# TensorE's order of the feed-forward chunks: up, up, down, down instead of up, down

### What is the reference?

```python
def _moe_ref(x, U, V, w_ch1, w_ch2):
    xt = x.transpose(0, 2, 1)
    h = xt @ U @ V
    u = x + h.transpose(0, 2, 1)
    ch = np.maximum(u @ w_ch1, 0.0) @ w_ch2     # inner width 2048
    return (u + ch).astype(np.float32)
```

### What does the change do?

TensorE's calls of `hidden` and `output` get another order. At chunk 0 of a block it issues `hidden` of chunk 1 as before; at odd chunks it issues no `hidden`; at even chunks from 2 on it issues `hidden` of that chunk and of the next. So its order in a block is h0 h1 o0 o1, h2 h3 o2 o3, and so on (h0 still behind the last `output` of the block before). ScalarE and VectorE call `ffn_order` with the default and keep h1 (0) h2 (1) h3 (2), where a number stands for that chunk's side jobs, routing stage and gate step. TensorE's own side jobs and routing matmuls stay at their chunk index, just ahead of that `output`.

```diff
-        def ffn_order(hidden, output, side, early=lambda stage: None, first_done=lambda: None, gate=lambda k: None):
+        def ffn_order(hidden, output, side, early=lambda stage: None, first_done=lambda: None, gate=lambda k: None,
+                      ahead=lambda f: (f + 1,)):
...
             hidden(0, 0)
             for b in range(NBLK):
                 for f in range(NFC):
-                    if f + 1 < NFC:
-                        hidden(b, f + 1)
+                    for chunk in ahead(f):
+                        if chunk < NFC:
+                            hidden(b, chunk)
                     for job in side_jobs(b, f):
                         side(job, n)
                         n += 1
...
-            ffn_order(hidden, output, side, early)
+            ffn_order(hidden, output, side, early, ahead=lambda f: () if f % 2 else (f + 1,) if f == 0 else (f, f + 1))
```

### What did one profiled run look like?

One profiled execution on the slowest core, in us unless ns is written; L12 is line 12 of the kernel. 1 busy time (PEld: TensorE's weight loads), 2 busy tenths in 40 slices (PEclk: granted clock), 3 DMA queues, 4 the chain that ended last, 5 costly groups with the idle time before them and its releaser, 6 DMA issues.

```text
span 837.2 us, 19414 instructions
## 1 busy us (share of the span) xinstructions
PE 816.2 (97%) x7695; PEld 752.1 (90%) x7695; DVE 410.2 (49%) x777; ACT 334.6 (40%) x791; POOL 253.2 (30%) x277
## 2 busy tenths in 40 slices
PE   7999999999999999999999999999999999999994
PEld 6899899799999899789988998999899999999994
DVE  4677777521145425524543763562484624515430
ACT  4677777411036316413622551462222523414320
POOL 4977788886000000000000000008632123114212
PEclk9999999999999999999999999999999999999998
DMA  6544442247532101101210220622521532511102
GB/s 167 137 134 135 113 113 78 68 126 51 1 76 64 38 38 54 48 13 52 65 35 38 51 64 1 212 66 78 194 75 50 187 108 95 178 40 56 56 14 73
DMA packets 36190, 67.90 MB, mean 81 GB/s; under 512 B 11400, under 2 KB 11528, under 8 KB 36136
## 3 DMA queue, kind: packets, MB, share of 16 engines
q1 hardware_dynamic: 26168, 44.90, 20.9%
q10 hardware_dynamic: 6512, 11.64, 4.8%
q0 software_dynamic: 3456, 10.62, 4.3%
HBM read 57.71 MB, written 9.45 MB: 80 GB/s over the span
## 4 chain that ended last, share of the span: by engine, by line
PE 93%; POOL 2%; issue 1%; ACT 1%; DVE 1%; POOLq 0%; DVEq 0%; ACTq 0%
PE bank L1724 24%; PE bank L1726 24%; PE bank L1725 24%; PE bank L1664 4%; PE bank L1634 4%; PE bank L1609 4%; PE bank L1619 1%; PE bank L1875 1%; PE bank L1771 1%; PE bank L1887 1%; PE bank L1597 1%; PE bank L1800 1%; PE bank L1650 1%; PE bank L1578 1%; PE bank L1795 1%
## 5 line engine op out<-in xcount | busy, mean ns | idle before, releaser
L1164 DVE SCALAR_TENSOR_TENSOR hid_lo<-bank,hid_hi 128x384 fp32r<-128x384 f32 x96 | 53.5, 558 | 212.8 <-ACT hid_hi L990 212.7
L1726 PE MATMUL bank<-uT_hi,W 128*128 128x384 f32 x384 | 129.6, 337 | 0.0
L1724 PE MATMUL bank<-uT_hi,W 128*128 128x384 f32 x384 | 129.4, 337 | 0.0
L1725 PE MATMUL bank<-uT_lo,W 128*128 128x384 f32 x384 | 128.9, 336 | 0.0
L990 ACT ACTIVATE hid_hi<-bank 128x384 fp32r<-128x384 f32 x96 | 46.9, 488 | 190.2 <-PE bank L1726 190.1
L1724 PE MATMUL bank<-W,hid_hi 128*128 128x512 f32 x288 | 113.7, 395 | 0.0
L1014 ACT ACTIVATE stage<-stage 128x512 f32<-128x512 f32 x135 | 84.6, 627 | 73.0 <-DVE stage L1195 66.5
L1726 PE MATMUL bank<-W,hid_lo 128*128 128x512 f32 x288 | 113.7, 395 | 0.0
L1725 PE MATMUL bank<-W,hid_hi 128*128 128x512 f32 x288 | 113.4, 394 | 0.0
L1195 DVE TENSOR_TENSOR stage<-rows,stage 128x512 f32<-128x512 f32 x135 | 89.0, 687 | 10.3 <-ACT stage L1014 8.5
L1724 PE MATMUL bank<-xT_hi,W 128*128 128x288 f32 x256 | 76.5, 299 | 0.7 <-DVE stage L1424 0.5
(11 more groups left out here) (280 smaller groups left out, 1577.2 us busy)
## 6 DMA issues: line engine op xcount, KB each, us to landing
raw<-in_moe_w SPq DMA_DIRECT2D x12, 1024.0 KB, 6.4
stage<-gate_rows ACTq DMA_DIRECT2D x38, 256.0 KB, 3.3
stage<-in_moe_w_ch SPq DMA_DIRECT2D x16, 512.0 KB, 4.4
qk_raw<-in_q SPq DMA_DIRECT2D x32, 144.0 KB, 3.6
vv<-in_v SPq DMA_DIRECT2D x32, 144.0 KB, 2.8
x_rows<-rows SPq DMA_DIRECT2D x6, 768.0 KB, 3.3
qk_raw<-in_k SPq DMA_DIRECT2D x30, 144.0 KB, 3.6
rows<-in_moe_w SPq DMA_DIRECT2D x3, 1024.0 KB, 5.5
```

The lines of the kernel that those rows point to most:

```text
L1164: dve.scalar_tensor_tensor(out=hid_lo[:, n % 2], in0=bank[:, HB[n % 2], 0:TOK], scalar=0.0, in1=hid_hi[:, n % 2].bitcast(F32), op0=ALU.max ...
L1724: pe.matmul(dst, lhs_hi, rhs_hi, start=start, stop=False)
L1725: pe.matmul(dst, lhs_hi, rhs_lo, start=False, stop=False)
L1726: return pe.matmul(dst, lhs_lo, rhs_hi, start=False, stop=stop)
```

### How long did it take before?

| | before |
|---|---|
| median of 3 executions (lowest to highest) | 838.6 us (838.14 to 839.01) |
| the profiled execution: its own time, its span | 839.36 us, 837.2 us |
| mean granted TensorE clock, share of full speed | 0.995 |
| TensorE matmul busy (share of the span) | 816.2 us (97%) |
| VectorE, ScalarE, GpSimd busy | 410.2, 334.6, 253.2 us |
| TensorE's share of the chain that ended last | 93% |
| one weight load for an up product, mean (384 of one line) | 188 ns |
| one eviction of an up product, mean | ScalarE 488 ns, VectorE 558 ns (96 each) |
| one gate product, one gate sum, mean | VectorE 687 ns, ScalarE 627 ns (135 each) |

### Faster or slower?

The kernel now needs 2.6% more time.

| | before | changed |
|---|---|---|
| median of 5 executions (lowest to highest) | 838.6 us (838.14 to 839.01) | 860.01 us (858.88 to 864.09) |
| ratio of the times, 95% interval | | 1.0259 (1.0243 to 1.0274) |
| profiled execution: span, mean granted TensorE clock | 837.2 us, 0.995 | 862.3 us, 0.991 |
| feed-forward part, first up to last down product (timeline) | 423.27 us | 446.93 us |

Slower by 21.4 us.

A forecast was written before the change was run, and what follows sets the result against it. TensorE was taken to set the feed-forward time; 22 us of gate-step waits plus 6 us of routing work gave +28 us, with nothing returned later. Forecast 866 us, 856 to 874 in 8 of 10 cases; slower 0.92.

The forecast's parts named there:

- Where the slack went: Feed-forward pairs: the partner's eviction behind a gate step ends at 5.09 us, wanted at 4.19, so 0.90 us short.
- the restart: TensorE starting again after such a wait, with a 188 ns weight load nothing hides; 0.90 us becomes an estimated 1.1.
- Twenty equal waits: Gate steps 1, 3, 5, 7 in blocks 1 to 5: the wait repeats 20 times, 22 us.
- Routing work, 6 us: Routing at odd indices: four stages (pick, count, order, rank) lengthen the loop by some 1.5 us each, 6 us.
- The new order saves TensorE nothing.: Feed-forward part: matmuls follow without a gap where up turns to down, 4.19 us per chunk, so no gain.
- The other side: Pairs pass with less loss, or queues run gate work early enough: about 838 us; same 0.05, faster 0.03.

### Why was the prediction right, and where its sum was off?

The main cause is shown: the changed kernel is 21.4 us slower (860.01 against 838.6 us) because TensorE, having done both up products of a pair of chunks, waits for the second one's eviction (ScalarE writes a finished up product out as `hid_hi`, then VectorE as `hid_lo`), and that eviction stands behind a gate step, three products on VectorE and three sums on ScalarE, in the unchanged order of those two engines. Its trace has 18 such waits, 16.3 us of idle time. With the gate steps of odd index moved behind both evictions, TensorE's order and all work kept, the kernel took 836.42 us, against 838.49 us of the kernel before beside it, and had none of these waits.

**Where the slack went.** The prediction said that before, a round of eviction and gate step takes ScalarE and VectorE 3.81 us, which 4.19 us of TensorE's work per chunk hide, and that the paired order lets TensorE reach the partner's down product 0.90 us too early, 1.1 us with the restart. A plain wait measured 0.81 us of idle time and lengthened a pair's down products from 4.12 us, where nothing waits, to 5.25 us: 1.13 us, so 0.32 us of restart beyond the idle time. Right. In the Trainium skill, "TensorE: Matmul & The Clock Gate", section "Step-by-step: what each phase is for", it says that TensorE may pull weight loads ahead but its matmuls stay in program order, and that no other engine reorders. The trace agrees: in block 1 TensorE had left chunk 3's up product at 253.09, but ScalarE's eviction of it started only at 255.0, with the end of the gate step's last sum, and nothing of TensorE's next up product, whose bank was free, was taken ahead of the waiting down product.

**Twenty equal waits.** The prediction counted the odd gate steps in five blocks and priced each alike, 20 waits of 1.1 us. TensorE's side work at odd chunks (jobs such as `mix` and `odd` that prepare the next block) stands just ahead of the waiting product and fills the wait in part. Rows of the changed kernel's TensorE timeline, the two matmuls of a `mix` job and the wait behind them, at chunk 9 of block 1: 0.35 us where a plain one is 0.81.

```profile
283.48 0.39 PE L1797 MATMUL bank<-z_hi,v_hl 128*128 128x512 f32 x1
283.71 0.40 PE L1798 MATMUL bank<-z_lo,v_hl 128*128 128x512 f32 x1
284.46 0.50 PE L1726 MATMUL bank<-W,hid_hi 128*128 128x512 f32 x1 [0.35 <-DVE hid_lo L1166]
```

Of the 20 places, 12 have the plain 0.81 to 0.82 us. In block 2 the pair of chunks 6 and 7 has no wait, since 4.4 us of the `odd` job stand there, and at the next pair the wait is for `z_lo`, 1.0 us, which VectorE writes right behind the late `hid_lo`.

**Routing work, 6 us.** The prediction gave four stages of the routing, which VectorE works between evictions, 1.5 us each on top of the plain waits. Block 4's four waits:

```profile
484.07 0.49 PE L1726 MATMUL bank<-W,hid_hi 128*128 128x512 f32 x1 [2.21 <-DVE hid_lo L1166]
...
495.34 0.50 PE L1726 MATMUL bank<-W,hid_hi 128*128 128x512 f32 x1 [1.11 <-DVE hid_lo L1166]
...
504.74 0.50 PE L1726 MATMUL bank<-W,hid_hi 128*128 128x512 f32 x1 [0.41 <-DVE hid_lo L1166]
...
515.90 0.80 PE L1726 MATMUL bank<-W,hid_hi 128*128 128x512 f32 x1 [2.08 <-DVE hid_lo L1166]
```

The count stage adds 2.21 - 0.81 = 1.40 us, the rank stage 2.08 - 0.35 = 1.73 us over a wait shortened by a `mix` job. The third, 0.41 us, is a plain wait in which TensorE's own products for the rank stage fill 0.40 us. The order stage adds only 0.30 us: it follows the gate products on VectorE and runs while ScalarE still sums. The pick stage, at a chunk with no gate step, made no wait. Together 3.4 us, not 6.

**"The new order saves TensorE nothing."** This step was wrong by a little. A chunk's time of 4.19 us was read whole, and that the matmuls follow without a gap was taken to mean that the turn from up to down is free. In pairs, two chunks take 8.31 us against 8.38. With the waits gone the kernel ran 2.1 us faster than before (0.8 to 2.6); 48 pairs at 0.07 us would be 3.4, and why less came was not looked for. With pairs only at chunks 10 to 15, 18 of the 48, it ran 0.7 us faster than before.

**The sum.** Idle 16.3 us and 18 restarts of 0.32 us (5.8 us), with 1.0 us for `z_lo`, are 23.1 us; less 2.1 us for the pairs, 21.0 us, against 21.4 measured and 28 predicted. (The waits are those of the one traced execution, without what its two falls of the clock cost; 21.4 is between medians.) The terms that were off are the routing work (6 for 3.4), the gate waits, part of which side work filled (22 for 19.7, which is 23.1 less 3.4), and the pairs' gain (0 for 2.1). All three erred towards a longer time and none made up for another, so the closeness is not a matter of luck. That nothing returns it later held: 244.1 us from the last down product to the end in both traces. The other side that the prediction named, pairs that run with less loss or gate work that is done early enough, came out in its first half alone, and that was worth 2.1 us; in the unchanged order the gate work stood ahead of the eviction.

### What carries over to other kernels?

When one engine's order is changed, walk through the program of the engines that feed it and look for optional work that stands between two results which are now wanted together; its length, less the work that the first engine still has in hand, is the wait per turn. An order that bunches the consumer's demands needs its producers bunched as well, with the work that nobody waits for behind them: here that turned a loss of 21.4 us into a gain of 2.1 us. Price each place by itself, since the consumer's own side work there can fill the wait.

### What did the runs show of the hardware?

The granted clock fell from 2.4 to 1.2 GHz for 3.4 us (by the rows below, 12 us x 0.14 / 0.5) behind each of the two longest waits of the profiled execution, 2.21 and 2.08 us; behind the 1.11 us wait and the shorter ones it stayed at the upper level. The stretches of the changed kernel that hold the falls, and 2 us within the first (engine busy times, then granted clock, DMA share, GB/s):

```profile
478.00:490.00 12.00, 9.79 (x42) 8.39 (x41) 7.42 (x23) 4.71 (x14) 0.00 (x0) 0.86 0.18 45
508.00:520.00 12.00, 9.91 (x42) 8.36 (x41) 7.32 (x20) 4.99 (x14) 0.00 (x0) 0.86 0.18 43
486.00:488.00 2.00, 2.00 (x7) 1.71 (x6) 1.42 (x9) 0.72 (x2) 0.00 (x0) 0.50 0.31 72
```

In the first of them matmuls of 512 columns follow one another at 0.43 us instead of 0.23:

```profile
485.45 0.63 PE L1728 MATMUL bank<-W,hid_lo 128*128 128x512 f32 x1
485.88 0.63 PE L1726 MATMUL bank<-W,hid_hi 128*128 128x512 f32 x1
```

Half of 2 x 3.4 us is 3.4 us, most of the 4.1 us by which this execution was longer than the median. In the kernel before there is no such fall in the feed-forward part. That these two waits brought the falls about, and why the other executions show a mean clock of 0.995, was not tried.

Taking products of 384 and of 512 columns in turn has a small price, though the timeline has no gap at the turn: up and down products of two chunks took 4.21 and 4.17 us apart, and 4.19 and 4.12 us in pairs. What makes the difference was not looked for.
